# Attention, a gated layer and routed experts in one kernel: another order for the first batch, for a pair's scores and for two maxima

### What does this kernel compute?

```python
# 1. attention, 8 heads of 64; heads 0-3: window of 32, heads 4-7: window of 128, every 4th position
scores = q @ k.T / 8; scores = where(mask, scores, -1e9)
x = softmax(scores) @ v                       # heads side by side: (4, 576, 512)
# 2. gated layer; x_prev is x one token earlier
xk = mu_k * x + (1 - mu_k) * x_prev;  xr = mu_r * x + (1 - mu_r) * x_prev
k = relu(xk @ w_k)                            # 512 -> 1024
y = sigmoid(xr @ w_r) * (k * k @ w_v)         # 1024 -> 512
# 3. four experts, each a causal attention with one head of 64; a token uses its best 2 experts
logits = y @ w_gate; w = softmax over the two largest
out = sum over the 2 experts e of w_e * (causal_attention(y @ wq[e], y @ wk[e], y @ wv[e]) @ wo[e])
```

### What does the change do?

1. SP loads q and k of pairs 2 and 3 ahead of chunk `r0`.
2. The four lists of the first batch: ACT makes the exponentials of pairs 0, 1 and 2 ahead of `r0`'s `hi`, and that of pair 3 ahead of `r1`'s; `k1` and `k2` move from the list to step 0 of the loop; the copies of the masks that later batches need move to the list's end. DVE takes the maximum of pair 3 ahead of pair 2's sums, and makes `r1`'s `lo`, which POOL made. PE applies pair 1 ahead of the transposes of pair 2.
3. `LO_STEP`: `v0` at step 2 (was 6), `v2` at 6 (was 8), `cv ck cq co` at 25, 29, 29, 33 (were 16 to 19).
4. SCORE moves to step 8p + 1 and EXP to 8p + 2 in all batches, so that pair p + 1's scores come directly behind pair p's APPLY.
5. The first `v` units of the first batch run in three phases (all hi·hi, then all hi·lo, then all lo·hi), and wait for the weights' `lo` only in the third.
6. The experts' projections wait for their own chunks alone.
7. In the first half of the first batch ACT makes `k_hi` directly behind its square, and not a step later.
8. In `dve_experts` the maxima of score tiles 2 and 3 are taken one after the other, ahead of tile 2's inverse.

```diff
-    HI_STEP = [None] * 5 + [1, 1, 2, 4, 6, 13, 14, 15, 16]
-    LO_STEP = [None] * 3 + [2, 4, 0, 6, 5, 8, 9, 16, 17, 18, 19]
+    HI_STEP = [None] * 3 + [0, 0, 1, 1, 2, 4, 6, 13, 14, 15, 16]
+    LO_STEP = [None] * 3 + [2, 4, 0, 2, 5, 6, 9, 25, 29, 29, 33]
...
-    SCORE, EXP, SOFT, TURN, APPLY = 2, 3, 4, 7, 9
+    SCORE, EXP, SOFT, TURN, APPLY = 1, 2, 4, 7, 9
...
-    FIRST_PE += [(1, TURN), (2, TURN), (1, APPLY), (3, TURN), (2, APPLY), (3, APPLY), ("warm", 4)]
-    FIRST_DVE = [(0, SCORE), (1, SCORE), (0, SOFT), (2, SCORE), (1, SOFT), (2, SOFT), (3, SCORE), ("mu", 0), (3, SOFT)]
-    FIRST_DVE += [("mix", 0), ("mix", 1), ("mix", 2), ("mix", 3)]
-    FIRST_ACT = [("hi", 0), (0, EXP), (1, EXP), (2, EXP), (0, TURN), ("hi", 1), (0, APPLY), (3, EXP), (1, TURN)]
-    FIRST_ACT += [(2, TURN), (1, APPLY), ("hi", 2), (3, TURN), ("hi", 3), (2, APPLY), (3, APPLY)]
-    FIRST_ACT += [("scale", 4), ("scale", 5), ("hi", 4), ("scale", 6), ("mix_hi", 4)]
-    FIRST_POOL = [("lo", 0), (0, SOFT), (1, SOFT), (2, SOFT), ("lo", 1), (3, SOFT)]
+    FIRST_PE += [(1, TURN), (1, APPLY), (2, TURN), (3, TURN), (2, APPLY), (3, APPLY), ("warm", 4)]
+    FIRST_DVE = [(0, SCORE), (1, SCORE), (0, SOFT), (2, SCORE), (1, SOFT), (3, SCORE), ("mu", 0), (2, SOFT), (3, SOFT)]
+    FIRST_DVE += [("mix", 0), ("mix", 1), ("lo", 1), ("mix", 2), ("mix", 3)]
+    FIRST_ACT = [(0, EXP), (1, EXP), (2, EXP), ("hi", 0), (0, TURN), (3, EXP), (1, TURN), (0, APPLY), ("hi", 1)]
+    FIRST_ACT += [(1, APPLY), (2, TURN), (3, TURN), (2, APPLY), (3, APPLY)]
+    FIRST_ACT += [("scale", 4), ("hi", 2), ("scale", 5), ("masks", 0), ("scale", 6), ("mix_hi", 4)]
+    FIRST_POOL = [(0, SOFT), (1, SOFT), ("lo", 0), (2, SOFT), (3, SOFT)]
...
             load_qk(sp, 0, 0)
             load_qk(sp, 0, 1)
-            load_chunk(sp, 0)
             load_qk(sp, 0, 2)
             load_qk(sp, 0, 3)
+            load_chunk(sp, 0)
...
+                if (b, half) == (0, 0):
+                    rest = range(FT - 2, FT)
+                    phases = {0: [(m, early, x) for x in range(3) for m in range(2)] + [(0, rest, x) for x in range(3)],
+                              1: [(1, rest, x) for x in range(3)]}
+                    for m, items, phase in phases.get(n, []):
...
-            for what in ("cv", "ck", "cq", "co"):
-                pe.wait_ge(chunk_lo[what, 0], 1)
...
                         nc.scalar.activation(slot, slot, ACT.Square).then_inc(squared, 1)
+                        act_item_hi(act_, b, u)
...
-                for u in TILE_UNITS[k]:
-                    dve_c_max(dve, b, u)
+                if k != BOTH_LAST[1]:
+                    for u in TILE_UNITS[k]:
+                        dve_c_max(dve, b, u)
+                if k == BOTH_LAST[0]:
+                    for u in TILE_UNITS[BOTH_LAST[1]]:
+                        dve_c_max(dve, b, u)
```

More of the change, by code:

```diff
@@ L177, in steps @@
     def steps(i):
-        return [(p, i - PER_PAIR * p) for p in range(PAIRS) if 2 <= i - PER_PAIR * p < 10]
-    SCORE, EXP, SOFT, TURN, APPLY = 2, 3, 4, 7, 9
+        return [(p, i - PER_PAIR * p) for p in range(PAIRS) if SCORE <= i - PER_PAIR * p <= APPLY]
+    SCORE, EXP, SOFT, TURN, APPLY = 1, 2, 4, 7, 9
     TURNED = [range(0, 4), range(4, 8), range(8, TA)]
@@ L593, in pe_dense @@
                 parts = {0: [(0, early), (1, early), (0, range(FT - 2, FT))], 1: [(1, range(FT - 2, FT))]}
+                if (b, half) == (0, 0):
[3 more added lines that the diff above has]
+                    for m, items, phase in phases.get(n, []):
+                        dst = (pe_mm_bank(pe, b, u - n + m) if 0 in items and phase == 0 else
+                               bank(MM, (u - n + m) % 2))[:, 0:HALF]
+                        for f in items:
+                            w_hi, w_lo = [t[:, f, m * 128:(m + 1) * 128] for t in wv2]
+                            x_hi, x_lo = [t[:, f * HALF:(f + 1) * HALF] for t in k2]
+                            if phase == 0:
+                                pe.wait_ge(chunk_hi, V_CHUNK + f // (FT // 4) + 1)
+                                pe.wait_ge(item_hi, f + 1)
+                                nc.tensor.matmul(dst, w_hi, x_hi, start=f == 0, stop=False)
+                            elif phase == 1:
+                                pe.wait_ge(item_lo, f + 1 + RING)
+                                nc.tensor.matmul(dst, w_hi, x_lo, start=False, stop=False)
+                            else:
+                                pe.wait_ge(chunk_lo["v", f // (FT // 4)], 1)
+                                last = nc.tensor.matmul(dst, w_lo, x_hi, start=False, stop=f == FT - 1)
+                    if n in phases:
+                        last.then_inc(mm_full, 1)
+                        return
                 for m, items in parts.get(n, [(n, range(0, FT))]):
@@ L596, in pe_dense @@
                     for f in items:
-                        if half == 0 and (n, m) == (0, 0) and f % (FT // 4) == 0:
-                            pe.wait_ge(chunk_lo["v", f // (FT // 4)], 1)
                         if (n, m) == (0, 0):
@@ L757, in pe_experts @@
         def pe_experts(pe, b, ahead):
-            for what in ("cv", "ck", "cq", "co"):
-                pe.wait_ge(chunk_lo[what, 0], 1)
             for what, n in PROJECTIONS:
+                if (what, n) == ("kq", 0):
+                    pe.wait_ge(chunk_lo["ck", 0], 1)
+                    pe.wait_ge(chunk_lo["cq", 0], 1)
+                if (what, n) == ("v", 0):
+                    pe.wait_ge(chunk_lo["cv", 0], 1)
                 dst = pe_mm_bank(pe, b, mm_index(what, n))
@@ L802, in pe_experts @@
             pe_attend(pe, b, PAIR_TILES - 1)
+            pe.wait_ge(chunk_lo["co", 0], 1)
             for n in range(NT):
@@ L1041, in act_batch @@
                     act_attention(act_, b + 1, i, TURN)
-                act_item_hi(act_, b, i - 1)
+                if not (0 < i <= B_UNITS and UNIT[i - 1][1] == "k" and squared_by_act(b, i - 1)):
+                    act_item_hi(act_, b, i - 1)
                 if ahead:
@@ L1077, in _ @@
                     act_chunk(act_, o)
-                    if o == 0:
-                        act_.wait_ge(const_ready, 2)
-                        nc.scalar.activation(ident2_up, ident2, ACT.Copy).then_inc(upper_ready, 1)
-                        nc.scalar.activation(band_up[:, IN_BANK:TA, :], band[:, IN_BANK:TA, :], ACT.Copy)\
-                            .then_inc(upper_ready, 1)
+                elif p == "masks":
+                    act_.wait_ge(const_ready, 2)
+                    nc.scalar.activation(ident2_up, ident2, ACT.Copy).then_inc(upper_ready, 1)
+                    nc.scalar.activation(band_up[:, IN_BANK:TA, :], band[:, IN_BANK:TA, :], ACT.Copy)\
+                        .then_inc(upper_ready, 1)
                 elif p == "scale":
```

1 line of the change is left out of this document (added).

### What did one profiled run look like?

The page is one execution under the profiler, slowest core; times in us unless marked ns, Lnnn a source line. Parts: engine busy times, 40 slices in busy tenths (PEclk is TensorE's granted clock), DMA queues, the critical chain, the costliest instruction groups (busy, mean ns, idle before and its releaser), DMA issues.

```text
span 546.8 us, 12317 instructions
## 1 busy us (share of the span) xinstructions
PE 531.0 (97%) x5042; PEld 474.5 (87%) x5042; DVE 335.3 (61%) x687; ACT 267.7 (49%) x692; POOL 230.0 (42%) x285
## 2 busy tenths in 40 slices
PE   7899898999999999999999999999999999999997
PEld 6789898998669999999767989999976899999765
DVE  4779959713588983930468895672247785630461
ACT  5788464223764534423484553432267463322484
POOL 7667765321354651431254554233044564230250
PEclk9899999999999999999999999999999999999999
DMA  8993110210003202201002120100000200000002
GB/s 298 341 347 96 46 40 39 78 34 1 2 24 109 63 17 78 62 18 34 2 1 88 46 78 1 34 2 1 2 2 1 86 2 1 2 1 1 1 1 88
DMA packets 8935, 29.62 MB, mean 54 GB/s; under 512 B 1200, under 2 KB 1200, under 8 KB 8880
## 3 DMA queue, kind: packets, MB, share of 16 engines
q1 hardware_dynamic: 6256, 24.12, 14.0%
q10 hardware_dynamic: 2624, 4.72, 2.7%
HBM read 24.12 MB, written 4.72 MB: 53 GB/s over the span
## 4 chain that ended last, share of the span: by engine, by line
PE 77%; ACT 7%; DVE 7%; POOL 5%; issue 1%; DMA 1%; SPq 0%; POOLq 0%; DVEq 0%; ACTq 0%
PE MM L568 21%; PE MM L570 19%; PE MM L569 19%; PE OA L556 3%; PE TR L719 2%; PE OA L742 2%; PE TR L541 2%; ACT c_prob L931 2%; PE SC L691 2%; PE SC L525 2%; POOL k_lo L1422 1%; ACT c_probT L944 1%; PE MM L691 1%; DMA raw_wr_lo<-in_w_r 1%; DVE c_negmax L1266 1%
## 5 line engine op out<-in xcount | busy, mean ns | idle before, releaser
L1422 POOL TENSOR_TENSOR k_lo<-ring,k_hi 128x288 fp32r<-128x288 f32 x64 | 55.8, 874 | 79.0 <-ACT k_hi L908 79.0
L1450 POOL TENSOR_SCALAR c_prob<-c_prob,c_inv,gates 128x512 f32<-128x512 f32 (+3 forms) x64 | 38.6, 612 | 100.3 <-DVE c_inv L1276 100.3
L568 PE MATMUL MM<-k_hi,wv_hi 128*128 128x288 f32 x256 | 76.2, 298 | 3.0 <-POOL wv_lo L1459 1.9
L568 PE MATMUL MM<-act_hi,wk_hi 128*128 128x288 f32 x256 | 77.5, 303 | 0.1
L569 PE MATMUL MM<-k_lo,wv_hi 128*128 128x288 f32 x256 | 75.5, 295 | 0.0
L569 PE MATMUL MM<-act_lo,wk_hi 128*128 128x288 f32 x256 | 75.3, 294 | 0.0
L570 PE MATMUL MM<-k_hi,wv_lo 128*128 128x288 f32 x256 | 75.3, 294 | 0.0
L570 PE MATMUL MM<-act_hi,wk_lo 128*128 128x288 f32 x256 | 75.2, 294 | 0.0
L1208 DVE RECIPROCAL gate_r<-gate_r 128x288 f32<-128x288 f32 x32 | 62.5, 1953 | 1.1
L1161 DVE SCALAR_TENSOR_TENSOR mix<-xT,one_less,mix 128x288 f32<-128x288 f32 x64 | 51.7, 811 | 8.9 <-ACT mix L1020 8.0
L568 PEld LDWEIGHTS MM<-k_hi,wv_hi 128*128 128x128 f32 x256 | 48.0, 187 | 3.9 <-POOL wv_lo L1459 2.1
(11 more groups left out here) (189 smaller groups left out, 1381.5 us busy)
## 6 DMA issues: line engine op xcount, KB each, us to landing
qkT<-in_qk SPq DMA_DIRECT2D x16, 591.5 KB, 3.8
vn<-in_v SPq DMA_DIRECT2D x16, 432.0 KB, 4.6
out_x<-c_prob ACTq DMA_DIRECT2D x16, 224.0 KB, 2.3
raw_wk_lo<-in_w_k SPq DMA_DIRECT2D x4, 512.0 KB, 16.5
raw_wv_lo<-in_w_v SPq DMA_DIRECT2D x4, 512.0 KB, 18.5
raw_wr_lo<-in_w_r SPq DMA_DIRECT2D x2, 512.0 KB, 8.2
out_x<-c_prob ACTq DMA_DIRECT2D x4, 256.0 KB, 2.0
raw_cv_lo<-in_c_v SPq DMA_DIRECT2D x1, 520.0 KB, 17.7
```

Of the source, the lines that this page charges most:

```text
L568: nc.tensor.matmul(dst, w2[0], x2[0], start=first, stop=False)
L1422: nc.gpsimd.tensor_tensor(lo, ring[:, ITEM[u] % RING, :], hi.bitcast(fp32), ALU.subtract)\
L1450: nc.gpsimd.tensor_scalar(prob_tile(u), prob_tile(u), c_inv[:, u:u + 1], gate, ALU.mult, ALU.mult).then_inc(c_prob, 1)
```

### What were the times without the change?

| | |
|---|---|
| median of 3 runs | 547.62 us (547.53 to 549.23) |
| the profiled execution | 548.58 us, span 546.8 us |
| PE busy | 531.0 us (97%) |
| DVE, ACT, POOL busy | 335.3, 267.7, 230.0 us |
| granted PE clock, mean over the span | 0.994 |
| read from HBM | 24.12 MB |

### What happened to the run time?

Run time went down by 1.0%.

The changed kernel took 543.55 us (median of 6 runs, 543.10 to 545.08), the kernel before, timed beside it, 549.35 (6 runs, 547.53 to 550.01). The ratio is 0.990 with a 95% interval of 0.9881 to 0.9918: 1.0% faster, 5.8 us. The forecast was 539.8 from a base of 547.62, 1.4% faster; the result lies at the very end of the range, 543.6. Of the 3.8 us between forecast and result, 1.7 is the base (these six runs of before have a median 1.73 higher than the three known at the time), and 2.05 is the sum, 7.85 against 5.80. The direction was right and the sum a third too large; its terms turn out to be off by more than that, in both directions.

The account below looks back on a forecast made before the run. PE bounds the kernel, busy 531.0 of 546.8 us. Savings 1.4 + 1.7 + 0.3 + 1.5 + 0.3 + 0.8 + 1.35 + 0.5 = 7.85 took the median 547.62 to 539.8 us; range 535.8 to 543.6.

Parts of the forecast that it names:

- what is late next at the `v` units: First batch's `v` units: the 1.87 us stall goes, 2.0 with restart; DVE, late next, takes back 0.3, leaving -1.7.
- DVE sets the first batch: Rival: DVE paces the first batch, losing the 1.7 at the `v` units and half of 1.4; 5.5 won, 542.1; chance 0.18.
- 24 matmuls (3.2 us): First `v` units: PE asks for `v2`'s `lo` at least this much later, so its 1.87 us stall goes.
- The first attention: Start of the first batch: reordered lists bring the product waiting for mix 2 to 28.2 from 31.37, 3.2 us earlier.
- full clock: Rival: the first attention's half-clock stretch runs at 1.0, winning 1.1 to 1.5 us more, 538.5; chance 0.14.
- ACT's jam: First `k` units: added `hi` chunks delay ACT's gates; units start at 36.9 and 39.2, leaving 1.4 of 3.2 us.
- The stall at 89.9: First batch, 1.50 us wait for POOL's probabilities: goes because `cq` and `co` move to steps 29 and 33; -1.5 us.
- own waits for chunks: Experts' projections: waiting for their own chunks alone costs nothing.
- The steady state: Two middle batches: 131.4 to 130.3 us each, from three joints, the 0.15 stall and 0.4 of the `k_lo` stall.
- The joint: Scores directly behind APPLY: 0.15 us saved each, bounds 0.10 to 0.21; nine in three loops, -1.35 us.
- The experts' maxima: Experts: tile 3's earlier maximum removes 0.14 of 0.29 us PE idle, four times; -0.5 us.
- slower: Rival: DVE waits for scores behind APPLY and holds the next unit's square; at 1.2 us per joint, 550.6; chance 0.06.

Follow-up runs that it names:

- exp_later: The changed kernel with EXP a step later, at 8p + 3, and SCORE kept at 8p + 1: 543.85 us, ratio 0.9909.
- v_in_turn: The changed kernel with the first `v` units' pass order and waits for `lo` chunks as before: 542.73 us, ratio 0.9883.
- v3_on_pool: v_in_turn with `v3`'s `lo` made by POOL at step 10 in place of DVE at step 9: 541.66 us, ratio 0.9859.
- lo_steps_back: The changed kernel with `v0`'s and `v2`'s `lo` back at steps 6 and 8 and `ck`'s at 26: 543.62 us, ratio 0.9893.
- first_as_before: The changed kernel with the first batch's four lists, SP's order and the steps of `k1`'s and `k2`'s `hi` as before: 544.77 us, ratio 0.9910.
- joints_alone: The kernel before with only SCORE and EXP moved, to 8p + 1 and 8p + 2: 546.17 us, ratio 0.9930.
- hi_steps_spread: ck_at_17 with `lo` of `v0`, `v2` at steps 6, 7 and `hi` of `v0`, `v1` at steps 2, 3: 541.39 us, ratio 0.9871.
- ck_at_17: v3_on_pool with `ck`'s `lo` at step 17 in place of 29: 542.76 us, ratio 0.9884.

### Why was the prediction right or wrong?

**The step that failed: what is late next at the `v` units.** "What is late next is DVE ... I charge 0.3." The engine was rightly named, the price wrong. Forecast for the units with their stall 1.7; the ledger has 0.57 (15.29 to 14.72). So of the 2.0 that the stall and its restart were to give back, 1.43 were lost and not 0.3. exp_later shows a wait of 1.79 on DVE, v_in_turn one of 0.90, and v3_on_pool that a chunk less on DVE gives 0.86 back; another 0.42 is the wait in the next paragraph. The reason given, that DVE "starts this stretch some 3.2 earlier", did not hold: the product of the first `v` unit came at 63.06 after and 64.57 before, 1.8 earlier when the starts are set equal. DVE idled for PE just ahead of it in both (0.35 and 0.70), so DVE itself was ready only 1.4 earlier. Part of its delay comes from the steps of `v0`'s and `v2`'s `lo` on POOL: with both back (lo_steps_back) it was ready 0.5 earlier still, 55.69 after the first maximum against 56.20. That POOL's chunks slow DVE's stood in the text only as a remark under a rival. That rival, "DVE sets the first batch", with 5.5 us won, is nearer to the measured 5.8 than the forecast. It had 0.18.

Beside it stands a wait that I had not seen at all: the phases ask for the second bank after 6 matmuls. I had counted edit 5 as free. It costs 0.42 (v_in_turn). The 24 matmuls (3.2 us) by which PE was to ask later for `v2`'s `lo` were miscounted too: before, it asked after 12, now after 28 (24, and 4 of the third phase), so 16, or 2.1 us. Nothing hung on it, as v_in_turn shows.

**The first attention.** Forecast -3.2, measured -2.60, and for a good part by another cause. The lists gave 1.20 to 1.63, the clock 0.9 to 1.0 (first_as_before, joints_alone); that was the rival "full clock", priced at 1.1 to 1.5 and given 0.14. Without the full clock less than 5.8 us would have been won, how much less no run shows. That the sum, which was made for the lower clock, comes as near as it does is therefore in part luck. My sum for the lists alone was too large: pair 0's exponential started at 8.68 (forecast 8.45, in an execution that began 0.25 later), and pair 3's subtraction was done at 16.75, 0.75 ahead of the forecast, thanks to the clock. Then DVE's list had an item that I had left out, `("mu", 0)`:

```profile
15.70 1.05 DVE L1148 TENSOR_TENSOR prob_early<-MM,neg_max 128x855 f32<-128x855 f32 x1
16.66 0.94 DVE L1398 TENSOR_SCALAR one_less<-mus 128x8 f32<-128x8 f32 x1
17.64 1.04 DVE L1156 TENSOR_REDUCE row_inv<-prob_early 128x9 f32<-128x855 f32 x1
```

It took 0.94 ahead of the sums of pairs 2 and 3, and POOL started pair 3's scaling at 21.19, not at 20.6. Before, this item took 0.16, at 18.70, and had idle time to stand in (2.85 us ahead of the sum at 21.70). Here it ends at 17.60 with POOL's chunk (15.22 + 2.36 = 17.58), as it does in first_as_before (2.15 long, to 21.00, the chunk to 20.96): it was long for the chunk beside it.

**ACT's jam.** Right in kind and place: PE idles 1.05 ahead of the first `k` unit. The profile names no releaser, but gate 2 was copied from 37.27 to 37.67, 0.10 ahead of PE's start. Forecast of the starts 36.9 and 39.2, measured 37.77 and 39.78. hi_steps_spread removed it, and so proved it. At step 7 I had 1.7 (with the stall of 0.26 gone); it was 0.96. The stall stayed, 0.27: scores a unit earlier don't help, because POOL makes `v0`'s `lo` ahead of the scaling. With `v0` at step 6 it goes (lo_steps_back). I had looked at `LO_STEP` only for what becomes late, not for what is put in the way.

**The stall at 89.9.** Forecast -1.5 and a joint of 0.15, measured -1.53 together. Right, and not by the scores' place: joints_alone, with `cq` and `co` where they were, takes 18.16 us from step 15 to step 23, before 18.30, the changed kernel 16.77.

**The experts' chunks.** I had put "own waits for chunks" at nothing. `ck`'s `lo` at step 29 ends at 111.2, and PE's first projection lost 0.54 on it; ck_at_17 gives 0.55 back.

**The steady state.** Forecast -1.0 for each batch, measured -1.37, and this made up for two thirds of the miss at the `v` units. The joint was taken at 0.15 between bounds of 0.10 and 0.21; it was the upper one. The rule of the Trainium skill ("TensorEngine Tiling (Array Packing)", Key Properties), by which only 0.10 would be saved, does not show between products, masks and scores here. The `k_lo` stall went whole, 0.77 with its restart and not 0.4, and the exponential had no part in it: exp_later keeps the gain. At step 23 the distance from the last product to the transposes went from 0.45 to 0.40, so the 0.15 stayed for two thirds.

**The experts' maxima.** Forecast -0.5, measured 0. I had read the 0.14 between the end of ACT's copy and PE's start as time that can be won. It is the handover from ACT to PE, it stays as it was, and so ACT's copy was as much a limit as POOL's scaling.

**The rival "slower"** did not come: no square was held behind scores to any effect, and the joints gained wherever the ledger lets them be read alone.

By the sum, in the order of the ledger: the first attention with the jam and step 7 -0.96 (forecast -1.7), the joint -0.24 (-0.15), the `v` units -0.57 (-1.7), the next stretch -1.53 (-1.65), the join to the experts +0.32 (-0.15), two batches -2.74 (-2.0), the experts 0 (-0.5).

### What carries over to other kernels?

When a stall is removed, work out when each other engine's result for the same instruction is ready, in its own list with every item counted; the wait one place behind was already there in this kernel, and nearly as long. When work of one engine is moved earlier, ask what now stands behind it on that engine and what runs beside it on the other: here `v0`'s `lo`, moved away from a stall, stretched a chunk of DVE's by 2.1 us, for which DVE had the time, and held back the probabilities, for which POOL had not. To compare two traces of a kernel whose start scatters, count from the first compute instruction behind the same loads.
